# Fused linear attention and two feed-forward layers: one ring of eight staging buffers for layer 2's weight pieces, with three pieces loaded earlier

**Profile.** One profiled execution on the slowest core, in us unless ns is written; L12 is line 12 of the kernel. 1 busy time (PEld: TensorE's weight loads), 2 busy tenths in 40 slices (PEclk: granted clock), 3 DMA queues, 4 the chain that ended last, 5 costly groups with the idle time before them and its releaser, 6 DMA issues.

```text
span 1000.5 us, 31301 instructions
## 1 busy us (share of the span) xinstructions
PE 919.4 (92%) x13248; PEld 872.5 (87%) x13248; DVE 655.5 (66%) x1135; ACT 438.2 (44%) x892; POOL 245.9 (25%) x453
## 2 busy tenths in 40 slices
PE   3479999989999989877999999999999999999997
PEld 3378998878899978776999999999999999999997
DVE  7967767767778855657655656575756556564734
ACT  3234454444445443246443535353534444353523
POOL 8676555745557540000000000000000000000000
PEclk9689999999999999998999999999999999999999
DMA  5735655565666553251010000000000000000000
GB/s 158 128 71 145 137 124 129 145 153 121 148 144 169 113 111 71 88 182 56 15 27 6 23 27 1 27 0 26 0 26 0 26 0 26 26 0 13 2 14 14
DMA packets 156813, 67.32 MB, mean 67 GB/s; under 512 B 120172, under 2 KB 146412, under 8 KB 156700
## 3 DMA queue, kind: packets, MB, share of 16 engines
q1 hardware_dynamic: 154588, 65.54, 27.5%
q10 hardware_dynamic: 2112, 0.13, 0.2%
HBM read 45.98 MB, written 19.66 MB: 66 GB/s over the span
## 4 chain that ended last, share of the span: by engine, by line
PE 63%; DVE 9%; POOL 8%; DMA 6%; issue 6%; SPq 4%; ACT 3%; DVEq 0%; ACTq 0%; POOLq 0%
PE acc L1104 6%; PE acc L1105 5%; PE acc L1106 5%; PE px L341 4%; PE mid L1104 4%; PE mid L1105 4%; PE mid L1106 4%; PE bank L1104 3%; PE bank L1106 3%; PE bank L1105 3%; POOL s_x L816 3%; POOL s_t L814 3%; SPq L232 3%; PE pq L402 2%; PE pa L310 2%
## 5 line engine op out<-in xcount | busy, mean ns | idle before, releaser
L1363 POOL TENSOR_TENSOR stats<-stats 128x1 f32<-128x1 f32 x24 | 13.2, 551 | 551.9 <-DVE stats L1425 551.9
L1450 DVE SCALAR_TENSOR_TENSOR stage<-mid,slopes 128x512 f32<-128x512 f32 x96 | 66.4, 691 | 107.7 <-ACT slopes L1291 107.7
L1104 PE MATMUL acc<-wo_h,act_h 128*128 128x320 f32 x384 | 122.0, 318 | 8.4 <-DVE act_l L1377 7.7
L1287 ACT ACTIVATE stage<-mid 128x512 f32<-128x512 f32 x96 | 57.1, 595 | 161.2 <-PE mid L1175 161.2
L1105 PE MATMUL acc<-wo_h,act_l 128*128 128x320 f32 x384 | 118.8, 309 | 0.0
L1106 PE MATMUL acc<-wo_l,act_h 128*128 128x320 f32 x384 | 118.5, 309 | 0.0
L1104 PE MATMUL mid<-zT_h,w_h 128*128 128x256 f32 x384 | 108.3, 282 | 7.6 <-DVE zT_l L1377 7.6
L1105 PE MATMUL mid<-zT_h,w_l 128*128 128x256 f32 x384 | 107.9, 281 | 0.0
L1106 PE MATMUL mid<-zT_l,w_h 128*128 128x256 f32 x384 | 107.5, 280 | 0.0
L793 POOL TENSOR_TENSOR al<-al,prod 40x512 f32<-40x512 f32 x48 | 70.8, 1475 | 101.7 <-DMA al<-a_features_first 89.2
L1291 ACT ACTIVATE slopes<-stage,minus_alpha 128x256 f32<-128x256 f32 x192 | 87.3, 502 | 3.1
(11 more groups left out here) (160 smaller groups left out, 2371.6 us busy)
## 6 DMA issues: line engine op xcount, KB each, us to landing
wkb<-wkb_features_first SPq DMA_DIRECT2D x46, 242.5 KB
rvu<-rv_features_first SPq DMA_DIRECT2D x48, 160.0 KB
l_scr<-lb SPq DMA_DIRECT2D x24, 256.0 KB, 4.4
x_scr<-x SPq DMA_DIRECT2D x24, 256.0 KB, 4.1
al<-a_features_first SPq DMA_DIRECT2D x48, 80.0 KB
sv<-v_time_first SPq DMA_DIRECT2D x48, 80.0 KB, 4.4
out<-y_sb SPq DMA_DIRECT2D x12, 320.0 KB, 2.2
d_scr<-s_x SPq DMA_DIRECT2D x12, 256.0 KB, 2.3
```

The source lines that it names most:

```text
L1104: pe.matmul(o, left[0], right[0], start=start, stop=False)
L1287: act.activation(neg[q % 2][:], mid[q % 2][:], ACT.Relu, scale=-1.0).then_inc(neg_ready, 1)
L1450: dve.scalar_tensor_tensor(out=act_f[q % 2][:], in0=mid[q % 2][:], scalar=0.0, in1=slope[q % 2][:], op0=ALU.max, op1=ALU.add).then_inc(act ...
```

**Starting point.**

- time, median of 3 runs: 999.49 us (996.43 to 1001.13)
- the profiled execution: its time / its span: 1002.32 us / 1000.5 us
- PE (TensorE matmul) busy: 919.4 us, 92%
- DVE (VectorE) busy: 655.5 us, 66%
- ACT (ScalarE) busy: 438.2 us, 44%
- POOL (GpSimd) busy: 245.9 us, 25%

**Computes.**

```python
def _attn_ref(r, k, v, w, a, b):          # B, H, S, D = 4, 8, 768, 40
    state = np.zeros((B, H, D, D))
    for t in range(S):
        y[:, :, t] = einsum('bhd,bhde->bhe', rt, state)
        Sa = einsum('bhde,bhe->bhd', state, at)
        state = state * wt[:, :, None, :] - einsum('bhd,bhe->bhde', Sa, bt) \
                + einsum('bhd,bhe->bhde', vt, kt)

def _moe_ref(x, w_in, w_out, g_ln):       # layer 1: 3072 tokens, 320 -> 1024 -> 320
    h = x @ w_in
    solu = h * softmax(h)
    return layernorm(solu) * g_ln @ w_out

def _moe2_ref(x, w_in, w_out, alpha):     # layer 2: 3072 tokens, 320 -> 2048 -> 320
    h = x @ w_in
    return (maximum(h, 0) + alpha * minimum(h, 0)) @ w_out
```

**Change tried.** Before, pieces 0 to 7 pass through four buffers (`stage0`, `stage1`, `slopes`, `stage2`), and pieces 8 to 15 through four others (`y_sb`, `late_stage` and the two `x_in`), each with its own semaphores. Pieces 0 to 3 are loaded beside the attention; 8, 10, 11, 9 and then 4 to 7 are issued after the attention's last output is stored. After, all eight buffers are one ring, filled in the order in which the pieces are split. Piece 6 (320 KB) is loaded beside attention step 22, and pieces 4 (320 KB) and 5 (384 KB) beside step 23, 4 ahead of pieces 0 and 1 and 5 behind them, all ahead of the store of the last output on the same DMA queue. Pieces 7 to 15 follow in order, and they no longer wait for that store.

```diff
--- before.py
+++ after.py
@@ -939,8 +939,7 @@
     early_loaded, early_gained = [sem(f"early_loaded{i}") for i in range(2)], sem("early_gained")
     early_high, early_low = sem("early_high"), sem("early_low")
     w1_loaded, w1_high, w1_low = sem("w1_loaded"), sem("w1_high"), sem("w1_low")
-    raw_loaded = [sem(f"raw_loaded{i}") for i in range(4)]
-    late_loaded = [sem(f"late_loaded{i}") for i in range(4)]
+    raw_loaded = [sem(f"raw_loaded{i}") for i in range(8)]
     high_ready, low_ready = sem("weights_high"), sem("weights_low")
     x_loaded, xT_high, xT_low = sem("x_loaded"), sem("xT_high"), sem("xT_low")
     h_done, max_ready, exp_ready, inv_ready2 = sem("h_done"), sem("max_ready"), sem("exp_ready"), sem("norm_inv_ready")
@@ -967,12 +966,12 @@
             rows = slice(2 * q - 2, 2 * q)
             wo2_piece[q - 1] = len(pieces)
             pieces.append((wts["w2_out"][:, rows], wo2[0][:, rows], wo2[1][:, rows]))
-    staging = [stage[0], stage[1], slopes, stage2]
-    late = [y_sb[:].rearrange("p a b -> p (a b)"), late_stage] + [z[:].rearrange("p k t -> p (k t)") for z in x_in]
-    STAGES, EARLY, BESIDE = len(staging), 8, 10
+    BESIDE = 10
+    staging = [stage[0], stage[1], slopes, stage2] + [z[:].rearrange("p k t -> p (k t)") for z in x_in]
+    staging += [y_sb[:].rearrange("p a b -> p (a b)"), late_stage]
+    home = [0, 1, 2, 3, 4, 5, 6, 7, 0, 1, 3, 4, 6, 5, 7, 3]
+    held = [[m for m in range(n) if home[m] == home[n]] for n in range(len(pieces))]
     second_x = late_stage[:, 0:KT * 2 * P].rearrange("p (k t) -> p k t", k=KT)
-    late_home = {n: (n - EARLY) % len(late) for n in range(EARLY, len(pieces))}
-    late_before = {n: [m for m in late_home if m < n and late_home[m] == late_home[n]] for n in late_home}
 
     def shaped(buffer, like):
 
@@ -984,13 +983,10 @@
         return shaped(stage[i % 2], first[i][0])
 
     def raw(n):
-        return shaped(staging[n % STAGES] if n < EARLY else late[late_home[n]], pieces[n][0])
+        return shaped(staging[home[n]], pieces[n][0])
 
     def wait_raw(eng, n):
-        if n < EARLY:
-            eng.wait_ge(raw_loaded[n % STAGES], 16 * (n // STAGES) + 16)
-        else:
-            eng.wait_ge(late_loaded[late_home[n]], 16 * len(late_before[n]) + 16)
+        eng.wait_ge(raw_loaded[home[n]], 16 * len(held[n]) + 16)
 
     def bank(c, t):
         return banks[0 if isinstance(c, int) and c == 0 else t]
@@ -1054,34 +1050,29 @@
         elif n == 22:
             sp.wait_ge(att["horner_taken"], 4 * (NG - 2))
             load_piece(sp, 2)
+            sp.wait_ge(att["d_out"][(NG // 2 - 1) % 2], NG // 4 * 16)
+            load_piece(sp, 6)
         elif n == NG - 1:
             sp.wait_ge(att["horner_done"], 4 * (NG - 1) + 1)
             load_x(sp, 1, second_x)
+            sp.wait_ge(att["horner_taken"], 4 * NG)
+            load_piece(sp, 4)
             sp.wait_ge(early_low, len(first))
             load_piece(sp, 0)
             load_piece(sp, 1)
+            load_piece(sp, 5)
 
     def load_piece(sp, n):
-        if n < EARLY:
-            wait(sp, low_ready, n - STAGES + 1)
-            sp.dma_start(raw(n), pieces[n][0]).then_inc(raw_loaded[n % STAGES], 16)
-        else:
-            if late_before[n]:
-                sp.wait_ge(low_ready, late_before[n][-1] + 1)
-            sp.dma_start(raw(n), pieces[n][0]).then_inc(late_loaded[late_home[n]], 16)
+        if held[n]:
+            sp.wait_ge(low_ready, held[n][-1] + 1)
+        sp.dma_start(raw(n), pieces[n][0]).then_inc(raw_loaded[home[n]], 16)
 
     def sync(sp):
+        sp.wait_ge(xT_low, 2)
+        for n in range(7, len(pieces)):
+            load_piece(sp, n)
         for saved in att["y_saved"]:
             sp.wait_ge(saved, NG // 2 * 16)
-        load_piece(sp, 8)
-        load_piece(sp, 10)
-        load_piece(sp, 11)
-        sp.wait_ge(xT_low, 2)
-        load_piece(sp, 9)
-        for n in range(4, EARLY):
-            load_piece(sp, n)
-        for n in range(12, len(pieces)):
-            load_piece(sp, n)
         sp.wait_ge(low_ready, len(pieces))
 
         def prologue():
@@ -1283,7 +1274,7 @@
             act.wait_ge(mid_done, c * PAIRS + q + 1)
             wait(act, act_ready, c * PAIRS + q - 1)
             if isinstance(c, int) and c == 0 and q == 0:
-                act.wait_ge(low_ready, EARLY)
+                act.wait_ge(low_ready, BESIDE)
             act.activation(neg[q % 2][:], mid[q % 2][:], ACT.Relu, scale=-1.0).then_inc(neg_ready, 1)
             act.wait_ge(neg_ready, c * PAIRS + q + 1)
             for f in range(2):
```

**Estimate beforehand.** The hand-over was taken as bound by splitting ten weight pieces, with pieces 4 to 7 late. Waits of 6.4 us, less 2.8 us store delay, plus 1.7 us clock: 5.3 us, slightly discounted, giving 994.4 us (990.8 to 998.3).

**Outcome.** The edit hardly moved the run time (-0.46%).

The kernel after takes 995.62 us (median of 20 runs, 990.4 to 1001.71) against 999.79 us for the kernel before (20 runs, 994.56 to 1010.86): a ratio of 0.9954, 95% interval 0.9935 to 0.9973. On another chip, with fewer runs of each, the ratio was 0.9979 (0.9944 to 1.0013), which by itself doesn't show a gain.

The account below looks back on a forecast made before the run.

Parts of the forecast that it names:

- What bounds the hand-over: the splitting, which waits for pieces issued too late: In the hand-over, the splitting of ten weight pieces bounds; ScalarE and VectorE stand still for pieces 4 to 7.
- The 6.4 us of waits go: In the hand-over, VectorE's 5.91 us idle before piece 4's low part and two short waits, 6.4 us together, vanish.
- The crowded queue holds the store for 2.8 us more: The last attention output's store, with 704 KB more ahead on its queue, takes up to 3.2 us longer, taken as 2.8.
- The first product comes 3.6 us sooner: At the first layer 2 product, 6.4 us of waits less 2.8 us of store delay leaves 3.6 us.
- The shorter pause saves most of 1.7 us of clock: After TensorE's pause, the first layer 2 products near 452 us escape most of the half clock, saving 1.7 us.
- The rest of the program stays as it was: Outside the hand-over, the rest of the step and the other eleven steps should stay as they are.
- the forecast sum of 5.3 us: Whole gain around the hand-over: 3.6 us from waits less store delay, plus 1.7 us of clock, discounted a little.
- The slower outcome that the prediction named, a store held for 8 us: Crowded queue holds the last store 8 us or more, splits start later, about 1001 us; slower by over 0.5%: chance 0.05.

**Why the prediction was right in sign and size, and where it leaned on chance.**

The main cause of the gain: ScalarE and VectorE no longer wait for weight pieces 4 to 7 in the hand-over from the attention to the feed-forward part. ScalarE's waits for weight pieces there fell from 7.0 us (6.50, 0.31, 0.21) to 0.73 us in one trace of the new kernel and 1.17 us in another. Between ScalarE's first split of a piece and the first layer 2 product this saved 6.7 and 6.1 us (17.97 and 17.53 us in two traces of the old kernel, 11.30 and 11.47 us in two of the new one). About 3 us are given back (2.7 to 3.8 us between the traces of the two kernels), since the last output's store stands behind 704 KB more on its queue. The measured sum was a gain of 4.2 us between the medians (999.79 to 995.62 us; ratio 0.9954, interval 0.9935 to 0.9973). The predicted 994.4 us lay 1.2 us below it, the range 990.8 to 998.3 us held it, and the chances had stood at 0.52 and 0.43 for more than 0.5% faster and for within 0.5%: the gain, 0.46%, fell just short of that mark, and its interval covers both sides. On a second chip the ratio was 0.9979 (0.9944 to 1.0013), a smaller gain, and not clear of none.

- **What bounds the hand-over: the splitting, which waits for pieces issued too late.** Right. A kernel with the same ring that loads none of pieces 4 to 6 early removed the wait as well, and took 50.2 us from the last store's issue to the next `layer1_out` (the second product of layer 1 for the following 256 tokens), against 58.9 and 58.3 us in two traces of the old kernel; its ratio was 0.9869 (0.9815 to 0.9923). Issuing them in order of use in the old buffers, where each waits for a low part, left four waits of 1.0 to 2.1 us and a ratio of 0.9975 (0.9937 to 1.0014). So the free buffer at the right moment is what counts, not the order by itself: in that kernel piece 4 was issued only when its buffer came free, 1.93 us after the store had landed and the splits had begun.
- **The 6.4 us of waits go.** Right. Piece 9 shares its buffer with piece 1, and ScalarE stood 0.7 to 1.2 us for it, but VectorE, whose idle time the 6.4 us were, lost less than 0.1 us to that.
- **The crowded queue holds the store for 2.8 us more.** Right. The store took 6.13 and 6.23 us in two traces instead of 3.39 us, and the first split came 6.20 and 6.30 us after its issue instead of 3.46 us (2.49 us in a second trace of the old kernel, so the price was 2.7 to 3.8 us). With pieces 4 to 6 issued behind it instead of ahead it took 3.13 us, and the first product came 2.99 us sooner. With 320 KB more ahead, the first split came 0.95 us later still, counted from the work on the last output. The Trainium skill, in "DMA: Bandwidth & Descriptors", section "Queues, rings and completion order", says that each DMA engine takes the descriptors of a queue in ring order; these traces agree (3.13 us with the loads behind the store, 6.13 us with them ahead).
- **The first product comes 3.6 us sooner.** Measured from the store's issue it was 3.93 us between the first traces (21.43 to 17.50 us) and 2.25 us between the second (20.02 to 17.77 us): the old kernel itself varied by 1.4 us here.
- **The shorter pause saves most of 1.7 us of clock.** This is the step that was wrong, as a matter of certainty. The price was right: with TensorE kept busy through the old pause, the stretch from the first layer 2 product to the next `layer1_out` shrank from 37.45 to 35.69 us. But the new kernel got it in one trace (35.72 us) and not in the other (37.33 us, against 38.28 us in the old kernel's second trace). In the first, a fall to half clock had come earlier (0.68 over 435 to 440 us), where TensorE's work was off the path, and the slowed work shortened the pause to 2.30 us. In the second, TensorE worked at full clock, stood 4.23 us and then ran its first products at half clock (0.57 over 452 to 456 us). A row that shows full clock over the first 4 us of an old pause was read as a promise for a pause of 4 us. The Trainium skill, in "TensorE: Matmul & The Clock Gate", section "What's actually happening", notes that one kernel can meet different numbers of slow matmuls at its start from run to run; these two traces show the like in the middle of a kernel.
- **The rest of the program stays as it was.** Right. From that `layer1_out` to the end it is 507.7 us, against 507.4 us before.

So the forecast sum of 5.3 us held in full only where the clock was spared: from the last store's issue to the next `layer1_out` the first traces of the two kernels give 5.7 us (58.88 to 53.22), and the second ones, with half clock behind the pause in both, 3.2 us (58.30 to 55.10). The measured 4.2 us lies between, and that the forecast time came within 1.2 us of it owes something to luck. The slower outcome that the prediction named, a store held for 8 us, did not come: the queue emptied in about 6 us.

What stays open: how often the fall of the clock misses the pause in the new kernel, and how much the attention part, whose last store was issued anywhere from 429.0 to 438.7 us in eight traces, adds to the spread of the times. A fall to half clock in attention step 22 showed in all four traces of kernels with the new ring and in one of four with the old buffers. So it doesn't need the change, and one of the four ring kernels issued the same transfers up to the last store as the old kernel; whether the change makes the fall more frequent is not shown. Nor did a run keep the ring and make its pieces wait until the store had landed, so what part of the gain comes from issuing them before that is not known.

**What to carry to other kernels.**

When transfers are moved earlier, look at what is issued behind them on the same queue: it may be a small store whose completion gates the next stage. Here loads whose data was wanted only after that store cost 3 us by going first, and the same loads issued right behind it came in time but for waits of 0.3 us. Give the free buffers to the pieces that are wanted first. Don't book clock as saved because a pause gets shorter: here pauses of 4.23 and 4.88 us were still followed by half clock, and one of 2.30 us and one of 0.65 us were not, in one trace each.

**What was not expected of the hardware.**

- Where TensorE's clock falls differs between traces of one kernel. The same stretch of the attention (step 22) ran at 1.00 in one trace of the kernel before (10.7 us between its stores) and at 0.50 to 0.69 in the other (13.2 us), with the same instructions.
- A fall of the clock need not cost time: in the first trace of the kernel after it came (0.68 over 435 to 440 us) in work that was off the path, and the products behind the pause, on the path, then ran at 1.00. Whether the one brought the other is not shown.
- The bytes ahead of the store did not cost the same each. From VectorE's start on the last output to the first split it took 3.21 to 4.18 us with 768 KB of pieces ahead (five traces), 6.93 and 7.05 us with 1472 KB (two) and 7.88 us with 1792 KB (one): 3.9 to 5.5 ns for a KB, then 2.6 to 3.0 ns. The reason is open.
